# Routed experts computed in 28 steps of two 64-row pieces instead of 31 tiles of 128 rows

## The diff under test

The expert stage takes 28 steps. A step has two pieces of 64 rows, each with an expert of its own; there are at most 55 pieces. The turned rows of piece 0 are held in the left 64 columns of the array and those of piece 1 in the right 64, and the weights stream: w1 in halves of 512 columns, w2 in 320. Piece 0's weights are read where they were loaded; piece 1's are copied to a fixed place, w1 by VectorE and w2 by ScalarE, and the rest rows of w1 of both pieces by VectorE. The first layer's output now has rows on the partitions, so eight transposes and a VectorE copy stand between the relu and the second layer. Each step loads its rows with two transfers, and the two expert numbers come from one value, e0 + 8 e1. The first layer of step 0 is put ahead of the gated layer's last output tile. The ten output weight transfers are issued one a chunk, after the other weights. 12 steps (24 pieces) are started from the first three batches, where it was 11 tiles.

```diff
+HALF_FF = E_FF // 2
-SORTED_TILES = ALL_TILES + EXPERTS - 1
+PIECE = 64
+PER_STEP = P // PIECE
+SORTED_PIECES = TOKENS // PIECE + EXPERTS - 1
+STEPS = -(-SORTED_PIECES // PER_STEP)
...
-FIRST = (BATCH - 1) * TILES - (EXPERTS - 1)
-NT = 32
+FIRST = 12
+NT = PER_STEP * STEPS
...
-                    if c == 0:
-                        gated.load_out(act, woutT, wgl)
+                    part = c - 1 - gated.transfers
+                    if 0 <= part < gated.OUT_PARTS:
+                        gated.load_out(act, woutT, wgl, part)
...
     def hidden(self, pe, turn, u):
...
+        e, _ = self.experts_of(pe, turn, u)
+        w.until_loaded(pe, e)
         pe.wait_ge(self.xt_out, self.FREE + t + 1)
         for half in range(2):
-            pe.wait_ge(self.w1_in, 3 * t + half + 1)
+            cols = slice(half * HALF_FF, (half + 1) * HALF_FF)
+            if half == 0:
+                pe.wait_ge(self.w1_in, t + 1)
             pe.wait_ge(self.h_out, self.FREE + 2 * t + half - 1)
-            for f in range(4):
-                col = (half * 4 + f) * P
-                for k in range(NK - 1):
-                    mm = pe.matmul(self.ps_h[half][:, f, :], side.w1_own[:, k, col:col + P], x[:, k, :],
-                                   start=(f == 0 and k == 0), stop=False, skip_group_check=True)
-            mm.then_inc(self.h_made, 1)
-        pe.wait_ge(self.w1_in, 3 * t + 3)
-        for f in range(4):
+            pe.sem_inc(self.passed, 1)
+            for k in range(NK - 1):
+                pe.matmul(self.ps_h[half][self.piece(0), :], x[:, k, self.piece(0)], w.w1[:, bass.ds(e, 1), k, cols],
+                          start=(k == 0), stop=False, skip_group_check=True)
+                pe.matmul(self.ps_h[half][self.piece(1), :], x[:, k, self.piece(1)], side.w1_own[:, k, cols],
+                          start=(k == 0), stop=False, skip_group_check=True)
+        for q in range(PER_STEP):
             for half in range(2):
                 kept = slice(half * self.REST, (half + 1) * self.REST)
-                mm = pe.matmul(self.ps_h[half][:, f, :], side.w1_rest_own[kept, f * P:(f + 1) * P], x[kept, NK - 1, :],
-                               start=False, stop=True, skip_group_check=True)
+                mm = pe.matmul(self.ps_h[half][self.piece(q), :], x[kept, NK - 1, self.piece(q)],
+                               side.w1_rest_own[kept, q, :], start=False, stop=True, skip_group_check=True)
         mm.then_inc(self.h_made, 1)
...
+    def turn_h(self, pe, turn, u):
...
+        pe.wait_ge(self.ht_out, self.FREE + t)
         pe.wait_ge(self.h_out, self.FREE + 2 * t + 2)
         for f in range(self.NF):
-            mm = pe.matmul(self.ps_y, side.hT[:, u % 2, f, :], self.weights.w2[:, bass.ds(e, 1), f, :],
+            mm = pe.transpose(self.ps_t[:, f * P:(f + 1) * P], side.h[:, f * P:(f + 1) * P], side.ident[:, :])
+        mm.then_inc(self.ht_made, 1)
+
+    def project(self, pe, turn, u, e):
...
+        pe.wait_ge(self.ht_out, self.FREE + t + 1)
+        pe.wait_ge(self.w2_in, t + 1)
+        pe.sem_inc(self.passed, 1)
+        for f in range(self.NF):
+            pe.matmul(self.ps_y[self.piece(0), :], side.hT[:, f, self.piece(0)], self.weights.w2[:, bass.ds(e, 1), f, :],
+                      start=(f == 0), stop=(f == self.NF - 1))
+            mm = pe.matmul(self.ps_y[self.piece(1), :], side.hT[:, f, self.piece(1)], side.w2_own[:, f, :],
                            start=(f == 0), stop=(f == self.NF - 1))
         mm.then_inc(self.y_made, 1)
...
+    def fetch_w2(self, act, turn, u):
...
+        if not isinstance(turn, int) or t >= 1:
+            act.wait_ge(self.y_made, t)
+        act.activation(side.w2_own[:, :, :], w.w2[:, bass.ds(e, 1), :, :].rearrange("p o f n -> p (o f) n"),
+                       ACT.Copy).then_inc(self.w2_in, 1)
...
+    def turned_h(self, dve, turn, u):
+        t = turn * self.SLOTS + u
+        dve.wait_ge(self.ht_made, t + 1)
+        dve.tensor_copy(self.side.hT.rearrange("p f n -> p (f n)"), self.ps_t).then_inc(self.ht_out, 1)
```

More of the change, by code:

```diff
@@ L127, in load_out @@
                       (woutT[0:n, k, :], w_outT[lo:lo + n, :])]
-        for dst, src in pairs:
-            eng.dma_start(dst, src).then_inc(self.out_loaded, 16)
+        dst, src = pairs[part]
+        eng.dma_start(dst, src).then_inc(self.out_loaded, 16)
     def load_tile(self, eng, i):
@@ L554, in later @@
     def later(self, c):
+        n = max(PER_STEP * FIRST, NT - PER_STEP * FIRST)
         sb = Carver(c.wide, 0, 2 * SEQ)
-        return (sb("over", EXPERTS, CAP), sb("past", NT, EXPERTS), sb("weighed", NT, EXPERTS), sb("te", NT),
-                sb("at", NT), sb("count", EXPERTS), sb("tiles", EXPERTS), sb("upto", EXPERTS), sb("weight", EXPERTS),
+        kept = (sb("count", EXPERTS), sb("tiles", EXPERTS), sb("upto", EXPERTS), sb("weight", EXPERTS),
                 sb("need", EXPERTS), sb("blank", PAY))
[L560 to L567, removed]
+        over = Carver(c.wide, sb.at, 2 * SEQ)("over", EXPERTS, CAP)
+        return (over, sb("past", n, EXPERTS), sb("weighed", n, EXPERTS), sb("te", n), sb("at", n),
+                sb("joint", n // PER_STEP)) + kept
     def table(self, dve, c, upto, weight, lo, n, extra, done):
         s, link = self.side, self.link
-        over, past, weighed, te, at = self.later(c)[:5]
-        past, weighed, te, at = past[:, 0:n, :], weighed[:, 0:n, :], te[:, 0:n], at[:, 0:n]
+        over, past, weighed, te, at, joint = self.later(c)[:6]
+        past, weighed, te, at, joint = past[:, 0:n, :], weighed[:, 0:n, :], te[:, 0:n], at[:, 0:n], joint[:, 0:n // PER_STEP]
         def per_tile(x):
@@ L586, in table @@
             link(dve, dve.scalar_tensor_tensor(at, at, extra, s.tile_no[:, 0:n], ALU.add, ALU.add))
-        link(dve, dve.tensor_scalar(at, at, float(BLANK_TILE), None, ALU.min))
+        link(dve, dve.tensor_scalar(at, at, float(BLANK_PIECE), None, ALU.min))
         link(dve, dve.tensor_scalar(te, te, float(EXPERTS - 1), None, ALU.min))
-        link(dve, dve.tensor_copy(s.tile_at[:, lo:lo + n], at))
-        dve.tensor_copy(s.tile_expert[:, lo:lo + n], te).then_inc(done, 1)
+        link(dve, dve.tensor_copy(s.piece_at[:, lo:lo + n], at))
+        by_step = te.rearrange("p (t q) -> p t q", q=PER_STEP)
+        link(dve, dve.tensor_copy(joint, by_step[:, :, PER_STEP - 1]))
+        for q in reversed(range(PER_STEP - 1)):
+            link(dve, dve.scalar_tensor_tensor(joint, joint, float(EXPERTS), by_step[:, :, q], ALU.mult, ALU.add))
+        dve.tensor_copy(s.step_experts[:, lo // PER_STEP:(lo + n) // PER_STEP], joint).then_inc(done, 1)
     def first_tiles(self, dve):
         s, c, link = self.side, self.made, self.link
-        over, past, weighed, te, at, count, tiles, upto, weight = self.later(c)[:9]
+        over, past, weighed, te, at, joint, count, tiles, upto, weight = self.later(c)[:10]
         link(dve, dve.memset(s.first[:, :], 0.0))
         dve.wait_ge(self.back, 16 * (BATCH - 1))
-        link(dve, dve.tensor_scalar(count[:, :], s.base[:, :], -float(P - 1), None, ALU.add))
+        link(dve, dve.tensor_scalar(count[:, :], s.base[:, :], -float(PIECE - 1), None, ALU.add))
         link(dve, dve.tensor_tensor(count[:, :], count[:, :], s.region[:, :], ALU.subtract))
@@ L622, in other_tiles @@
         dve.memset(blank[:, DM + 1:], NOWHERE).then_inc(self.blank_made, 1)
-        link(dve, dve.scalar_tensor_tensor(need[:, :], tiles[:, :], float(P), count[:, :], ALU.mult, ALU.subtract))
+        link(dve, dve.scalar_tensor_tensor(need[:, :], tiles[:, :], float(PIECE), count[:, :], ALU.mult, ALU.subtract))
         link(dve, dve.tensor_scalar(need[:, :], need[:, :], s.part_no[:, 0:1], None, ALU.is_le))
@@ L627, in other_tiles @@
         dve.tensor_copy(s.blank_slot[:, :], need[:, :]).then_inc(self.blank_slot_d, 1)
+    def other_tiles(self, dve):
+        s, c, link = self.side, self.made, self.link
+        over, past, weighed, te, at, joint, count, tiles, upto, weight, need, blank = self.later(c)
         link(dve, dve.tensor_tensor(weight[:, :], s.first[:, 1:EXPERTS + 1], tiles[:, :], ALU.subtract))
@@ L632, in other_tiles, with fill_blank_piece @@
         link(dve, dve.tensor_tensor_scan(upto[:, :], s.ones[:, 0:EXPERTS], tiles[:, :], 0.0, ALU.mult, ALU.add))
-        self.table(dve, c, upto[:, :], weight[:, :], FIRST, SORTED_TILES - FIRST, s.first[:, 0:1], self.all_known)
-    def fill_blank_tile(self, sp):
+        self.table(dve, c, upto[:, :], weight[:, :], PER_STEP * FIRST, NT - PER_STEP * FIRST, s.first[:, 0:1],
+                   self.all_known)
+    def fill_blank_piece(self, sp):
         blank = self.later(self.made)[-1]
@@ L1443, in gpsimd @@
             self.weights.enter(pool, e)
-        self.peeled(pool, self.put, 0, 3)
+        self.peeled(pool, self.put, 0, 4)
         routing.scatter(pool, self.LAST)
-        self.peeled(pool, self.put, 3, 4)
+        self.peeled(pool, self.put, 4, 5)
         routing.fill_blank_rows(pool, range(0, 4))
```

(133 more changed lines are left out.)

90 lines of the change are left out of this document (40 added, 50 removed).

## What the kernel has to compute

```python
def _moe2_ref(x, w_gate, w_local, w1, w2):
    for b in range(B):
        prev_e = -1
        for s in range(S):
            fresh_e = int(np.argmax(logits[b, s]))
            if s == 0 or local_gate[b, s] < 0.5:
                e = fresh_e
            else:
                e = prev_e if prev_e >= 0 else fresh_e
            prev_e = e
            ...
            h = np.maximum(x[b, s] @ w1[e], 0.0)
            out[b, s] = p[e] * (h @ w2[e])
```

## Where the time went without the edit

| | |
|---|---|
| time, median of 3 runs | 968.76 us (968.4 to 969.75) |
| profiled execution, its own time | 968.85 us |
| profiled execution, span | 967.1 us |
| TensorE busy | 938.5 us (97%) |
| VectorE / ScalarE / GpSimd busy | 434.6 / 250.3 / 243.8 us |
| TensorE in the chain that ended last | 97% |
| granted TensorE clock, mean | 0.982 of full |
| TensorE busy in 760 to 860 us | 100.00 us |

### One profiled run, no edit

One profiled execution on the slowest core, in us unless ns is written; L12 is line 12 of the kernel. 1 busy time (PEld: TensorE's weight loads), 2 busy tenths in 40 slices (PEclk: granted clock), 3 DMA queues, 4 the chain that ended last, 5 costly groups with the idle time before them and its releaser, 6 DMA issues.

```text
span 967.1 us, 54005 instructions
## 1 busy us (share of the span) xinstructions
PE 938.5 (97%) x24701; PEld 726.1 (75%) x24702; DVE 434.6 (45%) x958; ACT 250.3 (26%) x527; POOL 243.8 (25%) x226
## 2 busy tenths in 40 slices
PE   6988999999999999999999999999999999999995
PEld 5887999999999985555555555557888888888884
DVE  5465787777787742323233233252443222222220
ACT  0233444444444432102102102202121222212120
POOL 6434445555445510000020020020161011111101
PEclk8888999999999999999999999999999999999998
DMA  3264554434444323920110110139131111001000
GB/s 114 89 186 146 168 147 124 129 118 126 135 128 139 94 66 90 338 95 1 50 41 1 49 42 1 56 108 336 39 117 35 35 35 33 27 25 41 23 28 3
DMA packets 61396, 86.00 MB, mean 89 GB/s; under 512 B 22706, under 2 KB 40958, under 8 KB 61344
## 3 DMA queue, kind: packets, MB, share of 16 engines
q1 hardware_dynamic: 37232, 63.30, 21.1%
q10 hardware_dynamic: 21088, 13.32, 5.3%
q0 software_dynamic: 3024, 8.72, 2.5%
HBM read 72.47 MB, written 14.45 MB: 90 GB/s over the span
## 4 chain that ended last, share of the span: by engine, by line
PE 97%; issue 2%; ACTq 1%; ACT 0%; DVE 0%; POOL 0%; DVEq 0%; POOLq 0%
PE ps_D L1492 14%; PE ps_D L224 13%; PE ps_G L1474 6%; PE ps_E L1474 6%; PE ps_B L236 6%; PE ps_E L981 5%; PE ps_B L188 3%; PE ps_G L1481 3%; PE ps_D L1016 3%; PE ps_E L979 3%; PE ps_D L953 3%; PE ps_G L188 3%; PE ps_D L1054 2%; PE ps_E L188 2%; PE ps_A L958 2%; PE ps_B L958 2%
## 5 line engine op out<-in xcount | busy, mean ns | idle before, releaser
L1492 PE MATMUL ps_D<-room,hT 128*128 x496 | 139.2, 434 | 0.8 <-issue 0.8
L224 PE MATMUL ps_D<-room 128*128 128x384 f32 x384 | 126.7, 489 | 0.7 <-DVE room L291 0.7
L1492 PEld LDWEIGHTS ps_D<-room,hT 128*128 128x128 f32 x496 | 91.8, 190 | 35.9 <-issue 1.3
L224 PEld LDWEIGHTS ps_D<-room 128*128 128x128 f32 x384 | 72.1, 190 | 51.5 <-issue 1.6
L1435 POOL DMA_INDIRECT out<-y,token x31 | 35.6, 1149 | 257.4 <-DVE y L1599 224.1
L550 POOL DMA_INDIRECT sorted_rows<-rows,slot x24 | 23.9, 996 | 280.3 <-DVE slot L542 274.2
L1535 ACT ACTIVATE hT<-ps_G 128x512 f32<-128x512 f32 x31 | 18.5, 598 | 216.6 <-PE ps_E L1481 216.6
L1599 DVE TENSOR_SCALAR y<-ps_D,x_in 128x320 f32<-128x320 f32 x31 | 17.0, 550 | 126.2 <-PE ps_D L1492 126.2
L1582 DVE COPY w_own<-room 128x1024 f32 x62 | 45.0, 731 | 63.5 <-PE ps_G L1474 34.6
L291 DVE TENSOR_TENSOR room<-ps_D,room 128x384 f32<-128x384 f32 x32 | 17.8, 557 | 113.3 <-PE ps_D L224 113.3
L1234 DVE STREAM_TRANSPOSE room<-room 128x256 f32<-128x256 f32 x96 | 42.4, 441 | 57.2 <-ACT room L1123 57.2
(11 more groups left out here) (224 smaller groups left out, 1606.0 us busy)
## 6 DMA issues: line engine op xcount, KB each, us to landing
room<-in_moe_w SPq DMA_DIRECT2D x8, 1280.0 KB, 12.7
room<-in_moe_w SPq DMA_DIRECT2D x8, 1024.0 KB, 9.5
room<-in_vt SPq DMA_DIRECT2D x24, 320.0 KB, 3.2
room<-in_kb SPq DMA_DIRECT2D x46, 160.0 KB
x_in<-sorted_rows ACTq DMA_DIRECT2D x27, 161.0 KB, 2.3
room<-in_vo SPq DMA_DIRECT2D x24, 160.0 KB, 3.4
room<-in_rg SPq DMA_DIRECT2D x48, 80.0 KB
room<-in_r SPq DMA_DIRECT2D x48, 80.0 KB
```

The lines of the kernel that those rows point to most:

```text
L224: mm = pe.matmul(self.vs_bank[n % 2][:, 0:TH], self.v[:, s, d * P:(d + 1) * P], self.wspT[:, s, t * TH:(t + 1) * TH], start=(s == 0), stop ...
L1492: mm = pe.matmul(self.ps_y, side.hT[:, u % 2, f, :], self.weights.w2[:, bass.ds(e, 1), f, :], start=(f == 0), stop=(f == self.NF - 1))
```

## Measured

Change in run time: -0.28%.

The changed kernel takes 966.48 us, the median of 20 runs (963.98 to 970.52), against 969.25 us for the kernel before (20 runs, 965.62 to 971.23). The ratio is 0.9972, with a 95% interval of 0.996 to 0.9983: faster by 0.28%. The profiled execution has a span of 964.5 us, 2.6 less than before.

A forecast was written before the change was run, and what follows sets the result against it. TensorE was taken to bound the expert stage; 968.8 - 0.5 (steps) - 4 (early transfers) + 2 (end) gave about 966 us, set at 965.5 as the per-step shape cost may be smaller; range 954 to 982.

The forecast's parts named there:

- The early gain: Start of the recurrence: spreading the ten transfers removes TensorE's 2.87 us idling and slow running after it, about 4 us less.
- The column halves side by side: Expert stage: the two column halves work at once, so the columns that stream in a step stay the same as before.
- The step, put at 10.5 us: Expert stage: first layer 3.5, remainder and x 1.6, second layer 4.4, eight transposes 0.9, shape changes 0.1 us.
- Nothing won: Expert stage as a whole: 28 steps of 10.5 us, 294 us, against 31 tiles of 9.50, 294.5 us.
- the term -0.5 us: Expert stage's share in the sum: 294 us for the steps against 294.5 for the tiles.
- The end, put at +2 us: Last step: its w2 copy, 2.6 us, must follow the previous second layer, exposing some 2 us more than before.
- VectorE and ScalarE otherwise have room: Expert stage: apart from the last step's w2 copy, both engines have room in a step; no time was added for them.
- The strongest way to end slower: Expert stage: halves overlap only partly, or register arithmetic and waits open gaps; 0.5 us a step, about 980 us; slower 0.33.

## Afterwards

### Why the prediction was right, and where its terms were off

The forecast was 965.5 us in a range of 954 to 982, a little faster than before, and 966.48 was measured. The main cause of the outcome is as forecast, and it is not the expert stage: ten transfers of weights were no longer issued in one go by ScalarE's queue in chunk 0 of the recurrence. Spread, they go out one a chunk. The kernel before with the transfers spread and nothing else took 963.6 us (ratio 0.9948, interval 0.9929 to 0.9966), less than the whole change; the changed kernel with the transfers put back took 971.53 us (1.0036, 1.0023 to 1.005), more than the kernel before. That the forecast came within 1 us of the median is partly luck, as two terms that it did not have, one of 3 us up and one of 3.3 us down, cancel.

Point by point:

- **The early gain, put at 4 us: right in its place, a little small.** The issues stood in ScalarE's order in front of a copy out of PSUM that TensorE waited 2.87 us for. Timed both ways the transfers are worth 5 to 6 us (5.0 and 5.6 in the kernel before, by ratio and by medians; 5.1 by medians in the changed kernel and 6.2 by ratio). The estimate counted the wait and a slow stretch behind it. It left out that the wait at chunk 2 is longer too, 4.05 us before, 3.86 with the transfers put back, and 2.5 to 2.8 in the kernels with them spread. At that place ScalarE waits for a load of the recurrence's input to land: 5.45 and 5.26 us in the two kernels with the transfers in one go, 3.90 to 4.21 us in the five with them spread. Why the load comes later was not tested. In the profiled executions the lead at chunk 2 was even 9.2 us, because the one of before ran with the lower clock behind both waits (granted 0.66 from 50 to 60 us). With the transfers put back the clock stayed up behind the first wait and fell behind the second, so part of this differs from one execution to the next, and a single pair of traces overstates the term.

- **The column halves side by side: right.** The step streams two pieces at once, one in each half of the columns of the array. Their passes start 0.01 us apart and follow each other every 0.43 us for 512 columns, and with most of the right half's products left out a step took 10.55 us instead of 10.56. The Trainium skill, in "TensorE: Matmul & The Clock Gate", section "Measured speedup vs the span model", has a packed group take the length of one matmul and about 4 ns for every further tile; this trace agrees, with 0.01 us between the starts of the two tiles, the finest that it shows.

- **The step, put at 10.5 us: 10.56 measured.** The eight transposes of h take 1.02 us from start to start, and without seven of them the step took 9.80 us: they are on the path at full price. 28 steps of 10.56 us are 295.7 us. The forecast took 9.50 us a tile from a single tile; over 19 tiles it was 9.47, so 31 were 293.5. "Nothing won" was right, and the term -0.5 us should have been +2.2. The waits of the array on VectorE's copy of h, ScalarE's w2 copy and the arithmetic on registers do not show inside the ordinary steps: TensorE was busy 100.00 us of the stretch from 760 to 860. One step, though, took 12.90 us, with small gaps in its second layer that the profile puts down to no other engine. It was there in the changed kernel, also with the transfers put back (12.84) and with the table later (12.82), smaller with seven transposes left out (10.58 for 9.80), and not there where most of the right half's products were left out (10.55). It costs 2.3 us, and its cause was not tested.

- **The end, put at +2 us: +1.2 in the wait, and 3.3 less behind it.** The last second layer waited 1.99 us for its copy of w2 (2.34 us, where 2.6 was put). Before, the gap at that place was 0.81. The sum had no term for what follows. From the start of the last scatter to the end of the span it was 4.4 us in the changed kernel and in the four variants of it that were run, and 7.7 us in the kernel before, both as it was and with the transfers spread. The difference is in GpSimd's closing drain, 1.87 us for 5.22. So the end as a whole came 2.1 us earlier and not 2 later. What makes the drain shorter was not tested.

- **The step that failed: VectorE and ScalarE otherwise have room.** It holds in a step (100.00 us busy above), but the sum had no term for the tables. Pieces of half the size double the width of the table for the first steps, which VectorE makes in the middle of the last batch's gates, where it had no room left: TensorE waited 0.65 us for the next gate even before. It then waited 1.93, and the 12 passes behind the wait took 5.67 us for 3.97. Made one gate later, with nothing else changed, the table left TensorE no wait and the kernel took 963.23 us (0.9942, 0.9922 to 0.9963), 3 us less. The diff and the trace had this in part: the count over all pieces goes from 192 to 384 numbers, and its two instructions from 0.36 and 0.35 us to 0.56 and 0.55. That is 0.4 us of the 1.3 that the wait grew by. As much again is four instructions over 192 numbers for 88, and the rest mainly the packing of two expert numbers into one. The Trainium skill, in "VectorE: DVE Perf Modes", section "The TRN2 errata — SBUF-src ops pay a fixed extra latency per instruction", gives (N + 151) / 0.96 ns for such an fp32 operation, which is an estimate of 0.36 us for 192 and 0.56 for 384; the trace agrees with both in the first of the two instructions.

The traces of the two kernels nearly add up. From the start of the last output tiles to the end of the span the change took 320.8 us for 318.8, 2.0 more, and the terms above are +2.2 for the steps, +2.3 for the long one, +1.2 for the last wait and -3.3 behind the last scatter, together +2.4. TensorE's lead of 7.6 us over the kernel before at batch 2 of the gated layer, less 3.0 for the table and 2.0 for this stretch, is the 2.6 us between the two spans. The timed runs add up less closely, because the lead of the profiled pair is larger than the 5 to 6 us that the transfers are worth in timed runs. -5 to -6 for the transfers, +3 for the table and +2.4 for the expert stage are +0.4 to -0.6 us, where -2.8 was measured (-1.6 to -3.9 by the interval). The timed kernels leave about nothing for the expert stage, give or take some 3 us (0.9942 with the table later against 0.9948 with the transfers alone, each known to 2 us), and this was not settled further. That the first layer of step 0 now stands ahead of the last output tile was not tried by itself.

The strongest way to end slower, gaps or a partial overlap of half a microsecond a step, did not come: gaps are in one step of 28, and a partial overlap in none.

### What to carry to other kernels

Smaller pieces waste fewer padded rows, but what they save has to pay for every group that each step adds on the bounding engine: here 3 of 31 tiles, 28.5 us, just about paid for the eight transposes in each of 28 steps, 28.6 us. When index tables grow with the number of pieces, look where they are made: a few tenths of a microsecond an instruction on an engine that is not the bottleneck are on the path if they stand in front of the one result that the bottleneck waits for. And a row of transfers issued by a computing engine is a block of time on that engine: issue them one at a time between its work, and measure such a small part of a large change by itself, since it may be the whole gain. Last, a forecast that hits the time can still have missed terms that cancel: compare the trace with each term, down to the program's last instruction.

### What the runs showed of the hardware

- A wait of TensorE can cost more than its length, and not always the same. Behind 2.87 us of idling groups took 1.50 and 1.65 us for 0.88 and 0.93 in one execution, and their usual time in another; behind 1.93 us the twelve passes of the gated layer took 5.67 us for 3.97 in three traces, and 3.97 in that of the kernel with most of the right half's products left out (640.00 to 643.97).
- Four array tiles of 64 x 64 ran at once: four of the remainder rows' passes of 512 columns start within 0.02 us (808.20 to 808.22) and the other four at 808.68 to 808.70. All eight took 1.02 us, where one pass of 512 columns in a row of others takes 0.43.
- A transpose of 128 columns in fp32 adds 0.11 us when others surround it (seven fewer: 0.76 us less a step); its record alone says 0.33.
- What follows the last scatter is part of the time and need not be the same in two kernels: GpSimd's closing drain took 5.22 us in both kernels with tiles of 128 rows and 1.87 us in all five with pieces of 64.
